# Experts' logits with the gate weights as the stationary operand, a quarter of the dimensions in each of four column tiles

## The chip, the cores and the metric

One kernel runs on one core of a Trainium2 chip. The metric is the device time of one execution in microseconds (us); for the kernel before it is the median of three runs. The engines are named as the profile names them: PE is TensorE's matmuls and PEld its weight loads, DVE is VectorE, ACT is ScalarE, POOL is GpSimd, SP is SyncE, which here only issues DMAs.

## The reference, cut to what matters

```
x  = attention(q, k, v)            # 4 x 8 heads x 576 x 64, window of 128
x  = (s * relu(x @ w_in)**2 + b) @ w_out            # 2304 tokens, 512 -> 2048 -> 512
logits = x @ w_gate                                 # 512 -> 8 experts
noise_scale = log1p(exp(x @ w_noise))               # 512 -> 8
noisy  = logits + noise_scale * noise
top2   = the two largest of each row; weights = softmax over those two
out[token] += weight * (relu(x[token] @ w1[e]) @ w2[e])   # for each of its two experts e
```

The change concerns the two small products `x @ w_gate` and `x @ w_noise`, which the kernel computes together as 16 logits a token.

## The kernel before, in words

The tokens go through the first network in T1 = 6 tiles of TOK1 = 384 (BLK1 = 3 blocks of 128). Each tile is worked in C1 = 16 slots `c`, and LAG = 2 further ones. In slot `c` TensorE makes the first product of chunk `c` (L1309 to L1311: 12 matmuls of 384 columns, since each product of fp32r parts is high by high, low by high, high by low) and the second product of chunk `c - 2` (9 matmuls of 512 columns). The beats of the attention of the next tile stand between these products: `scores` (L1256, L1257), `transposes` (L1277) and every fourth beat `weigh_values` (L1290), whose stationary operand has 64 columns, so that the two heads of a pair write to partitions 0 to 63 and 64 to 127 of `o_bank`.

The routing of tile t - 1 is laid into the slots of tile t, in an order written out by hand for each engine. `route_slot` is TensorE's side: the finished `x2` is transposed in slots 0 to 2 (L1328), ScalarE copies it to `x2T` (L690), in slot 5 come the logits (L1335), in slot 10 (9 in the last tile) the ranks (L1342). The logits of a tile are 3 blocks by 4 quarters of the 512 dimensions: for each, 128x128 of `x2T` is stationary and the 16 columns of `w_route` are moving, and the four quarters add up in PSUM. All of this is plain fp32; the profile records each fp32 product as two weight loads and two matmuls, so 12 products are 24 records.

ScalarE takes the softplus of the noise logits at the end of its slot 6, and VectorE chooses the two experts in its slot 7 (`choose`, L925 to L943). The same engines split the weights into high and low parts (ScalarE L666, VectorE L894) two rounds ahead through two staging buffers which SyncE fills. Tile 5's routing is done inside `first_tile` of the experts, with the logits behind the first product of chunk 1 and the ranks behind that of chunk 3; there TensorE writes the logits to `misc[1]`. After that come eight experts, each a tile of 384 rows and then blocks of 128 rows as many as it has tokens for.

Semaphores carry all order: `x2T_ready` counts the copied blocks, `lg_ready` the finished logits of a tile, `mask_ready` the choices, and `const_in` the small constants, which every engine awaits before its first tile.

Of the kernel before, what the change touches and what calls it, by code (L numbers as in the profile page):

```python
# [13 lines left out]
P = 128  # L14
# [35 lines left out]
VS = 3  # L50
SROUNDS = C1 + (T1 - 1) * (C1 // 2) + C2
NOWHERE = float(1 << 20)
SCALE = D ** -0.5
NEG = 1.0e9
EPS = 1.0e-9
# [48 lines left out]
def build(nc, a, out):  # L104
# [8 lines left out]
    with ctx:  # L113
# [10 lines left out]
        x2 = sb("x2", [P, BLK1, RW], F32)  # L124
        x2T = sb("x2T", [P, KD, TOK1], F32)
        sb_scale = sb("sb_scale", [P, 2], F32)
        w_route = sb("w_route", [P, KD, 2 * E], F32)
        noise = sb("noise", [P, NBLK, E], F32)
        before = sb("before", [P, P], BF16)
        ones = sb("ones", [P, P], BF16)  # L130
# [58 lines left out]
        with actx:  # L189
# [26 lines left out]
        spare = x2T[:].rearrange("p k n -> p (k n)")  # L216
        tile_no, inside, below, y_no = [
            spare[:, i * G * E:(i + 1) * G * E].rearrange("p (g e) -> p g e", g=G) for i in range(4)]
        fetched = spare[:, 0:BLK2 * DM].rearrange("p (b d) -> p b d", b=BLK2)
        hidden = relu[:].rearrange("p r n -> p (r n)")[:, 0:F2]  # L220
        gb_hi = g_hi[:].rearrange("p r n -> p (r n)")[:, 0:F2]
# [46 lines left out]
        x2_copied = sem("x2_copied")  # L268
        x2_turned = sem("x2_turned")
        x2T_ready = sem("x2T_ready")  # L270
        lg_ready = sem("lg_ready")
        z_exp = sem("z_exp")
        soft = sem("soft")
# [42 lines left out]
        b_out_done = sem("b_out_done")  # L316

        STEPS = 22
        CONSTS = 10
        WHOLE_AB = T1 * C1  # L320
        EARLY_LOADS = SROUNDS // EARLY * 32

# [48 lines left out]
        with nc.Block(no_gpsimd_drain=True) as block:  # L371
            @block.sync
            def _(sp):
# [16 lines left out]
                for hp in range(HP):  # L390
# [1 line left out]
                load_v(0)  # L392
                sp.dma_start(seam_f, a["seam"]).then_inc(seam_in, 16)
                load_v(1)
                consts = ((sb_scale, "scale_bias"), (w_route, "w_route"), (noise, "noise"),
                                 (before_f, "before"), (iota_e, "iota_e"), (region, "region"),
                                 (iota_g, "iota_g"), (edge, "edge"), (token, "token"),
                                 (row_no, "row_no"))
# [197 lines left out]
            def _(act):  # L596
# [91 lines left out]
                def copy_x2T(t, j, of):  # L688
                    act.wait_ge(x2_turned, t * BLK1 + j + 1)
                    act.activation(x2T[:, :, j * P:(j + 1) * P], of[:].rearrange("p (k n) -> p k n", k=KD),  # L690
                                   ACT.Copy).then_inc(x2T_ready, 1)

                def softplus(t, lg):
                    act.wait_ge(lg_ready, t + 1)
                    act.activation(z[:], lg[:, 0:BLK1 * 2 * E].rearrange("p (b e) -> p b e", b=BLK1)[:, :, E:],
                                   ACT.Exp).then_inc(z_exp, 1)
                    act.wait_ge(z_exp, t + 1)
                    act.activation(z[:], z[:], ACT.Ln, bias=one[:, 0:1]).then_inc(soft, 1)
# [37 lines left out]
                for t in range(T1):  # L736
                    for c in range(C1 + LAG):
                        if t >= 1 and c == 0:
                            copy_out(t - 1)
                        if t >= 1 and 1 <= c <= BLK1:  # L740
                            copy_x2T(t - 1, c - 1, o_bank)
                        if t == T1 - 1 and c == C1 + 1:
                            round_rows(0)
                        if t >= 1 and c != C1 and round_at(t, c) is not None:
                            r, _, p, use = round_at(t, c)
                            round_weights(r, p, use)
                        if c < C1:
                            relus(t, c)
                        if 1 <= c <= C1:
                            round_g(t, c - 1)  # L750
                        if beat_at(t, c) is not None:
                            beat(beat_at(t, c))
                        if (t == 0 or c == C1) and round_at(t, c) is not None:
                            r, _, p, use = round_at(t, c)
                            round_weights(r, p, use)
                        if t >= 1 and c == 6:
                            softplus(t - 1, o_bank)
                        if t >= 1 and c == 8:
                            second_weight(t - 1)
                def tile(e, lo, more, other, later):  # L760
# [21 lines left out]
                def first_tile():  # L782

                    def relu_of(c):
                        act.wait_ge(h2_ready, c + 1)
                        if c >= GR:
                            act.wait_ge(chunk2_used, c - GR + 1)
                        act.activation(g_hi[:, c % GR, :], h_bank[c % 2][:, 0:TOK2], ACT.Relu).then_inc(gh2_ready, 1)

                    copy_out(T1 - 1)  # L790
                    round_later(0, 0, C2)
                    relu_of(0)
                    for j in range(BLK1):
                        copy_x2T(T1 - 1, j, misc[j])
                    round_later(0, 1, C2 + 1)
                    relu_of(1)
                    round_later(0, 2, C2 + 2)
                    round_later(0, 3, C2 + 3)
                    softplus(T1 - 1, misc[1])
                    relu_of(2)  # L800
                    second_weight(T1 - 1)
                    for c in range(3, C2):
                        relu_of(c)
                        if c < C2 - 1:
                            round_later(0, c + 1, C2 + c + 1)
                    act.wait_ge(table_ready, 1)
                    round_block(0, h_bank[0])
                    round_rows(1)
# [18 lines left out]
            def _(dve):  # L827
# [92 lines left out]
                def choose(t, logits_at):  # L920

                    link, step = chain(t, 0)
                    lg = logits_at[:, 0:BLK1 * 2 * E].rearrange("p (b e) -> p b e", b=BLK1)[:, :, 0:E]
                    dve.wait_ge(soft, t + 1)
                    link(dve.tensor_tensor(noisy[:], z[:], noise[:, t * BLK1:(t + 1) * BLK1, :], ALU.mult))  # L925
                    link(dve.tensor_tensor(noisy[:], noisy[:], lg, ALU.add))
                    for j in range(BLK1):
                        done = dve.max(top[:, j, :], noisy[:, j, :])
                    link(done)
                    dve.tensor_tensor(gap[:], top[:, :, 1], top[:, :, 0], ALU.subtract).then_inc(gap_ready, 1)  # L930
                    for j in range(BLK1):
                        done = dve.max_index(top_at[:, j, :], top[:, j, :], noisy[:, j, :])
                    link(done)
                    link(dve.tensor_copy(top_f[:], top_at[:, :, 0:2]))
                    for k in range(2):
                        done = dve.tensor_tensor(hot[:, k], iota_e[:],
                                                 top_f[:, :, k:k + 1].broadcast_to([P, BLK1, E]), ALU.is_equal)
                    link(done)
                    link(dve.tensor_tensor(mask[:], hot[:, 0], hot[:, 1], ALU.add))
                    link(dve.tensor_copy(earlier[:, 0, :], seen[:]))  # L940
                    link(dve.tensor_tensor(earlier[:, 1, :], earlier[:, 0, :], mask[:, 0, :], ALU.add))
                    link(dve.tensor_tensor(earlier[:, 2, :], earlier[:, 1, :], mask[:, 1, :], ALU.add))
                    dve.tensor_tensor(seen[:], earlier[:, 2, :], mask[:, 2, :], ALU.add).then_inc(mask_ready, 1)  # L943
                    dve.wait_ge(mask_ready, t + 1)
                    return step[0]
# [293 lines left out]
            def _(pe):  # L1239
# [86 lines left out]
                def turn_x2(t, j, to):  # L1326
                    for k in range(KD):
                        done = pe.transpose(to[:, k * P:(k + 1) * P], x2[:, j, k * P:(k + 1) * P], ident[:])  # L1328
                    done.then_inc(x2_turned, 1)

                def logits(t, to):
                    for j in range(BLK1):
                        pe.wait_ge(x2T_ready, t * BLK1 + j + 1)
                        for k in range(KD):
                            done = pe.matmul(to[:, j * 2 * E:(j + 1) * 2 * E], x2T[:, k, j * P:(j + 1) * P],  # L1335
                                             w_route[:, k, :], start=(k == 0), stop=(k == KD - 1))
                    done.then_inc(lg_ready, 1)

                def rank(t):
# [36 lines left out]
                def route_slot(t, c):  # L1376
# [6 lines left out]
                    if c == 5:  # L1383
                        if t < T1 - 1:
                            pe.wait_ge(xl_ready, t * BLK1 + 4)
                        logits(t - 1, o_bank)
                    if c == (9 if t == T1 - 1 else 10):
                        if t < T1 - 1:
# [106 lines left out]
                def first_tile():  # L1495

                    pe.wait_ge(xl2_ready, 1)
                    for c in range(C2 + LAG):
# [10 lines left out]
                            for j in range(BLK1):  # L1509
                                turn_x2(T1 - 1, j, misc[j])  # L1510
                        if c == 1:
                            pe.wait_ge(x2T_ready, T1 * BLK1)
                            logits(T1 - 1, misc[1])
                        if c == 3:
                            rank(T1 - 1)
# [25 lines left out]
def constants():  # L1541
# [15 lines left out]
        "ident": np.eye(P, dtype=np.float32),  # L1557
        "distance": np.concatenate([distance, distance[:, 0:P]], axis=1).astype(np.float32),
        "seam": seam,
        "before": np.triu(np.ones((P, P), np.float32), 1),  # L1560
        "iota_e": np.broadcast_to(experts, (P, BLK1, E)).copy(),
        "region": np.broadcast_to(experts * N, (P, BLK1, E)).astype(np.float32),
# [7 lines left out]
def laid_out(x):  # L1570

    def by_block(v):
# [4 lines left out]
    w1 = x["moe2_w1"].reshape(E, KD, P, C2, P).transpose(2, 0, 3, 1, 4).reshape(P, E * C2, DM)  # L1577
    w_out = x["moe_w_out"].reshape(C1, P, DM).transpose(1, 0, 2)
    w2 = x["moe2_w2"].reshape(E, C2, P, DM).transpose(2, 0, 1, 3).reshape(P, E * C2, DM)
    gates = np.concatenate([x["moe2_w_gate"], x["moe2_w_noise"]], axis=1)  # L1580
    both = np.concatenate([x["moe_s"], x["moe_b"]])
    return {
        "qk": np.stack([by_block(x["q"]), by_block(x["k"])], axis=3),
# [1 line left out]
        "w_first": np.concatenate([w_in, w1], axis=1),  # L1585
        "w_second": np.concatenate([w_out, w2], axis=1),
        "scale_bias": np.broadcast_to(both, (P, 2)),
        "w_route": gates.reshape(KD, P, 2 * E).transpose(1, 0, 2),
        "noise": x["moe2_noise"].reshape(NBLK, P, E).transpose(1, 0, 2),
    }  # L1590

# [12 lines left out]
```

## Time and profile before

| what | value |
|---|---|
| time, median of 3 runs | 1074.19 us (1071.3 to 1076.55) |
| span of the profiled execution, first to last instruction | 1070.6 us |
| its own time | not listed apart from the three runs; the span lies 0.7 us under the lowest and 3.6 us under the median |
| mean granted clock of TensorE | 0.995 |
| TensorE busy with matmuls | 97% of the span |
| VectorE, ScalarE, GpSimd busy | 61%, 45%, 11% |

The shares are averages over the attention's start, the six tiles and the experts. In the timelines the first number is the start in us from the span's start and the second the duration; an "x24" is a row of merged records. The start of one matmul to the start of the next is what one costs when they follow each other; the duration includes the time in the pipeline, and overlaps with the next.

### The profile page before, as it was taken

How to read it: one execution, taken by the hardware profiler on the slowest of the kernel's cores; microseconds unless marked ns; L12 is line 12 of the kernel's file. 1: busy time of each engine (PE TensorE's matmuls, PEld its weight loads, DVE VectorE, ACT ScalarE, POOL GpSimd, SP SyncE). 2: the span in 40 equal slices, each digit the busy share in tenths (PEclk: the TensorE clock that was granted, in tenths of full speed). 3: DMA queues.
4: the chain of work that ended last, by engine and by line, in shares of the span. 5: the costliest groups of instructions: out<-in, count | busy, mean ns of one | idle time of the engine just before them, and what ended most of it. 6: DMA issues, size and time to landing. Idle time of an engine off the chain costs nothing.

```text
span 1070.6 us, 18162 instructions
## 1 busy us (share of the span) xinstructions
PE 1039.5 (97%) x5846; PEld 913.8 (85%) x5847; DVE 656.7 (61%) x1955; ACT 480.1 (45%) x988; POOL 118.1 (11%) x122
## 2 busy tenths in 40 slices
PE   5799999999999999999999999999999999999997
PEld 4588888889889888889989888888888889889896
DVE  6888767776876776764666845654545535536422
ACT  7776655565556555544445233333323323224211
POOL 0000000200010020020021111211121111111211
PEclk9899999999999999999999999999999999999999
DMA  6556744544553242222374515352523525324312
GB/s 190 161 189 199 256 148 138 190 164 152 182 172 124 84 149 89 70 99 73 111 240 138 189 60 171 97 186 71 179 82 97 194 77 174 129 77 135 112 49 99
DMA packets 76473, 147.04 MB, mean 137 GB/s; under 512 B 12012, under 2 KB 12652, under 8 KB 76272
## 3 DMA queue, kind: packets, MB, share of 16 engines
q1 hardware_dynamic: 67440, 125.91, 37.2%
q0 software_dynamic: 8960, 20.21, 5.4%
q8 instruction: 39, 0.64, 0.3%
q14 instruction: 34, 0.28, 0.1%
HBM read 125.09 MB, written 46.78 MB: 161 GB/s over the span
## 4 chain that ended last, share of the span: by engine, by line
PE 90%; DVE 3%; ACT 2%; issue 2%; DMA 1%; SPq 1%; DVEq 0%; POOL 0%; POOLq 0%; ACTq 0%
PE bank L1309 23%; PE bank L1311 23%; PE bank L1310 23%; PE bank L1452 8%; PE bank L1290 3%; PE bank L1277 2%; PE bank L1335 1%; PE bank L1256 1%; PE bank L1460 1%; PE bank L1257 1%; PE bank L1396 1%; DMA rows<-rows_scratch 1%; PE bank L1403 1%; DVE x_sc L845 1%; ACT x_sc L614 1%
## 5 line engine op out<-in xcount | busy, mean ns | idle before, releaser
L1309 PE MATMUL bank<-w_hi,g_hi 128*128 128x512 f32 x312 | 127.7, 409 | 1.2 <-DVE g_lo L1193 1.2
L1311 PE MATMUL bank<-w_hi,g_lo 128*128 128x512 f32 x312 | 122.5, 393 | 0.0
L1310 PE MATMUL bank<-w_lo,g_hi 128*128 128x512 f32 x312 | 121.9, 391 | 0.0
L672 ACT ACTIVATE relu<-bank 128x384 f32<-128x384 f32 x96 | 47.2, 491 | 164.4 <-PE bank L1311 164.3
L900 DVE SCALAR_TENSOR_TENSOR relu<-relu,sb_scale 128x384 f32<-128x384 f32 x96 | 59.3, 617 | 67.8 <-ACT relu L672 67.8
L536 POOL DMA_INDIRECT rows_scratch<-x,slot x36 | 39.3, 1091 | 511.8 <-DVE x L981 502.7
L767 ACT ACTIVATE g_hi<-bank 128x384 fp32r<-128x384 f32 x56 | 27.5, 492 | 141.5 <-PE bank L1311 141.5
L1160 DVE SCALAR_TENSOR_TENSOR g_lo<-bank,g_hi 128x384 fp32r<-128x384 f32 x56 | 31.2, 557 | 72.6 <-ACT g_hi L767 72.3
L614 ACT ACTIVATE x_sc<-x_sc,least 128x256 f32<-128x256 f32 (+1 forms) x144 | 69.9, 488 | 12.6 <-DVE least L845 12.4
L777 ACT ACTIVATE relu<-bank 128x512 f32<-128x512 f32 x34 | 20.3, 597 | 116.3 <-PE bank L1452 116.3
L845 DVE CUSTOM_DVE_ANT_0 x_sc<-bank,nbias 128x256 f32<-128x256 f32 (+1 forms) x144 | 52.9, 405 | 30.2 <-PE bank L1257 22.3
L1311 PEld LDWEIGHTS bank<-w_hi,g_lo 128*128 128x128 f32 x312 | 58.6, 188 | 13.3
L894 DVE TENSOR_TENSOR w_now_lo<-stage_a,w_now_hi 128x1024 fp32r<-128x1024 f32 x48 | 58.7, 1223 | 17.6 <-ACT w_now_hi L666 17.5
L1309 PEld LDWEIGHTS bank<-w_hi,g_hi 128*128 128x128 f32 x312 | 58.7, 188 | 12.1 <-issue 2.7
L1309 PE MATMUL bank<-x_hi,w_hi 128*128 128x384 f32 x192 | 66.0, 344 | 0.7 <-DVE x_lo L866 0.7
L1310 PEld LDWEIGHTS bank<-w_lo,g_hi 128*128 128x128 f32 x312 | 58.9, 189 | 9.0
L1309 PE MATMUL bank<-x_hi,w_now_hi 128*128 128x384 f32 x192 | 66.3, 345 | 0.0
L1309 PE MATMUL bank<-w_other_hi,g_hi 128*128 128x512 f32 x160 | 65.1, 407 | 0.1
L1193 DVE TENSOR_TENSOR g_lo<-bank,g_hi 128x512 fp32r<-128x512 f32 x34 | 23.5, 692 | 67.6 <-ACT g_hi L779 65.6
L1311 PE MATMUL bank<-x_hi,w_lo 128*128 128x384 f32 x192 | 64.8, 337 | 0.0
L1311 PE MATMUL bank<-x_hi,w_now_lo 128*128 128x384 f32 x192 | 64.8, 337 | 0.0
L1310 PE MATMUL bank<-x_lo,w_hi 128*128 128x384 f32 x192 | 64.7, 337 | 0.0
(210 smaller groups left out, 2786.5 us busy)
## 6 DMA issues: line engine op xcount, KB each, us to landing
stage_a<-in_w_first SPq DMA_DIRECT2D x92, 256.0 KB, 2.9
stage_a<-in_w_second SPq DMA_DIRECT2D x92, 256.0 KB, 3.1
qk_raw<-in_qk SPq DMA_DIRECT2D x144, 128.0 KB, 2.7
y_scratch<-in_blank SPq DMA_DIRECT2D x13, 768.0 KB, 6.2
stage_b<-in_w_first SPq DMA_DIRECT2D x28, 256.0 KB, 2.8
stage_b<-in_w_second SPq DMA_DIRECT2D x28, 256.0 KB, 3.3
rows_scratch<-in_blank SPq DMA_DIRECT2D x8, 774.0 KB, 6.7
rows<-rows_scratch SPq DMA_DIRECT2D x8, 774.0 KB, 6.7
```

The source lines that it names most:

```text
L536: pool.indirect_dma_start(out=rows_dram, out_offset=bass.IndirectOffsetOnAxis(ap=slot[:, j, k:k + 1], axis=0), in_=x2[:, j, :], in_offset= ...
L614: done = act.activation(x_sc[:, i % XS, s, 0:keys], x_sc[:, i % XS, s, 0:keys], ACT.Exp, scale=-1.0, bias=least[:, hp, s:s + 1], accum_out ...
L672: act.activation(relu[:, (t * C1 + c) % GR, :], h_bank[c % 2][:, 0:TOK1], ACT.Relu).then_inc(relu_ready, 1)
L845: done = dve.tensor_tensor_reduce(out=x_sc[:, i % XS, s, 0:keys], in0=s_of(i)[:, s * 256:s * 256 + keys], in1=nbias[:, 2 * hp + s, first:f ...
L894: dve.tensor_tensor(ring_a(1, p), stage(r % EARLY), ring_a(0, p).bitcast(F32), ALU.subtract).then_inc(w_ready, 1)
L900: dve.scalar_tensor_tensor(out=r, in0=r, scalar=sb_scale[:, 0:1], in1=r, op0=ALU.mult, op1=ALU.mult).then_inc(sq_ready, 1)
L1160: dve.scalar_tensor_tensor(out=g_lo[:, c % GR, :], in0=h_bank[c % 2][:, 0:TOK2], scalar=0.0, in1=g_hi[:, c % GR, :].bitcast(F32), op0=ALU. ...
L1290: done = pe.matmul(o_bank[s * D:(s + 1) * D, hp * P:(hp + 1) * P], v_sb[:, b % VS, hp * P + s * D:hp * P + (s + 1) * D], pT[:, hp, (2 * s ...
L1309: pe.matmul(psum, lh, rh, start=(first and n == 0), stop=False)
L1310: pe.matmul(psum, lh, rl, start=False, stop=False)
L1311: done = pe.matmul(psum, ll, rh, start=False, stop=(last and n == len(pairs) - 1))
L1452: done = pe.matmul(h_bank[half][:], x[:, k, :], w[(0, 1, 0)[m % 3]][:, cs, k * P:(k + 1) * P], start=m == 0, stop=m == 3 * KD - 1)
```

## The change

The operands of the logits change places. `w_route` gets 32 columns for each quarter of the dimensions (16 gates and 16 zeros), and is stationary; all 384 tokens of `x2T` are moving. Quarter k writes to partitions 32k to 32k + 31, that is to a column tile of its own of TensorE's array, so there are four products of 384 columns (`gate_parts`) where there were 12 of 16 columns. They leave four partial sums of the transposed logits. ScalarE copies them (128x384) over the first quarter of `x2T`; then three products with a 0/1 matrix `pick` as the moving operand add the four parts and turn them back, 16 logits for each of 128 tokens (`logits`). In the tiles `gate_parts` stands in slot 5, the copy at the head of ScalarE's slot 6, `logits` in slot 6, the softplus at the head of ScalarE's slot 7 (it was at the end of slot 6). In the experts' first tile `gate_parts` stands behind the first product of chunk 1 and `logits` behind that of chunk 2. `pick` is one more constant to load.

```diff
@@ sizes and tiles @@
+GC = P // KD
+LG = TOK1
-        w_route = sb("w_route", [P, KD, 2 * E], F32)
+        w_route = sb("w_route", [P, KD, GC], F32)
+        pick = sb("pick", [P, 2 * E], F32)
+        parts = x2T[:, 0, :]
+        parts_ready = sem("parts_ready")
+        parts_copied = sem("parts_copied")
-        CONSTS = 10
+        CONSTS = 11
@@ SyncE @@
-                consts = ((sb_scale, "scale_bias"), (w_route, "w_route"), (noise, "noise"),
+                consts = ((sb_scale, "scale_bias"), (w_route, "w_route"), (pick, "pick"), (noise, "noise"),
@@ ScalarE @@
+                def copy_parts(t, lg):
+                    act.wait_ge(parts_ready, t + 1)
+                    act.activation(parts, lg[:, 0:TOK1], ACT.Copy).then_inc(parts_copied, 1)
+
                 def softplus(t, lg):
                     act.wait_ge(lg_ready, t + 1)
-                    act.activation(z[:], lg[:, 0:BLK1 * 2 * E].rearrange("p (b e) -> p b e", b=BLK1)[:, :, E:],
+                    act.activation(z[:], lg[:, LG:LG + BLK1 * 2 * E].rearrange("p (b e) -> p b e", b=BLK1)[:, :, E:],
@@ ScalarE, the loop over tiles @@
                             copy_x2T(t - 1, c - 1, o_bank)
+                        if t >= 1 and c == 6:
+                            copy_parts(t - 1, o_bank)
+                        if t >= 1 and c == 7:
+                            softplus(t - 1, o_bank)
...
-                        if t >= 1 and c == 6:
-                            softplus(t - 1, o_bank)
@@ ScalarE, first_tile @@
                     relu_of(1)
+                    copy_parts(T1 - 1, misc[1])
                     round_later(0, 2, C2 + 2)
                     round_later(0, 3, C2 + 3)
                     softplus(T1 - 1, misc[1])
@@ VectorE, choose @@
-                    lg = logits_at[:, 0:BLK1 * 2 * E].rearrange("p (b e) -> p b e", b=BLK1)[:, :, 0:E]
+                    lg = logits_at[:, LG:LG + BLK1 * 2 * E].rearrange("p (b e) -> p b e", b=BLK1)[:, :, 0:E]
@@ TensorE @@
+                def gate_parts(t, to):
+                    pe.wait_ge(x2T_ready, t * BLK1 + BLK1)
+                    for k in range(KD):
+                        done = pe.matmul(to[k * GC:(k + 1) * GC, 0:TOK1], w_route[:, k, :], x2T[:, k, :],
+                                         start=True, stop=True)
+                    done.then_inc(parts_ready, 1)
+
                 def logits(t, to):
+                    pe.wait_ge(parts_copied, t + 1)
                     for j in range(BLK1):
-                        pe.wait_ge(x2T_ready, t * BLK1 + j + 1)
-                        for k in range(KD):
-                            done = pe.matmul(to[:, j * 2 * E:(j + 1) * 2 * E], x2T[:, k, j * P:(j + 1) * P],
-                                             w_route[:, k, :], start=(k == 0), stop=(k == KD - 1))
+                        done = pe.matmul(to[:, LG + j * 2 * E:LG + (j + 1) * 2 * E], parts[:, j * P:(j + 1) * P],
+                                         pick[:], start=True, stop=True)
                     done.then_inc(lg_ready, 1)
@@ TensorE, route_slot @@
                     if c == 5:
                         if t < T1 - 1:
                             pe.wait_ge(xl_ready, t * BLK1 + 4)
+                        gate_parts(t - 1, o_bank)
+                    if c == 6:
                         logits(t - 1, o_bank)
@@ TensorE, first_tile @@
                         if c == 1:
-                            pe.wait_ge(x2T_ready, T1 * BLK1)
+                            gate_parts(T1 - 1, misc[1])
+                        if c == 2:
                             logits(T1 - 1, misc[1])
@@ host: constants and layout @@
+        "pick": np.tile(np.eye(GC, 2 * E, dtype=np.float32), (KD, 1)),
-    gates = np.concatenate([x["moe2_w_gate"], x["moe2_w_noise"]], axis=1)
+    gates = np.concatenate([x["moe2_w_gate"], x["moe2_w_noise"], np.zeros((DM, GC - 2 * E), np.float32)], axis=1)
-        "w_route": gates.reshape(KD, P, 2 * E).transpose(1, 0, 2),
+        "w_route": gates.reshape(KD, P, GC).transpose(1, 0, 2),
```

## Rows read from the trace of the kernel before

**Rows 1.** The page: the span, TensorE's busy time, the chain by engine.

```profile
span 1070.6 us, 18162 instructions
...
PE 1039.5 (97%) x5846; PEld 913.8 (85%) x5847; DVE 656.7 (61%) x1955; ACT 480.1 (45%) x988; POOL 118.1 (11%) x122
...
PE 90%; DVE 3%; ACT 2%; issue 2%; DMA 1%; SPq 1%; DVEq 0%; POOL 0%; POOLq 0%; ACTq 0%
```

**Rows 2.** Windows, all engines: busy us (instructions) of each engine, granted clock, DMA share.

```profile
48.00:574.40 526.40, 520.77 (x3234) 469.08 (x3232) 373.75 (x1096) 301.73 (x669) 33.53 (x30) 1.00 0.47 149
574.45:577.85 3.40, 3.40 (x13) 3.40 (x13) 3.19 (x18) 0.51 (x2) 0.00 (x0) 0.50 0.84 266
```

**Rows 3.** Groups of instructions: the logits' products (count, busy us, mean ns).

```profile
L1335 PE MATMUL bank<-w_route,x2T 128*128 128x16 f32 x144 | 16.5, 259 | 0.0
```

**Rows 4.** TensorE's timeline around one stage of logits (start us, us).

```profile
167.42 0.39 PE L1311 MATMUL bank<-w_now_hi,g_lo 128*128 128x512 f32 x1
167.65 2.75 PE L1335 MATMUL bank<-w_route,x2T 128*128 128x16 f32 x24
170.25 0.36 PE L1256 MATMUL bank<-qk_hi 128*128 128x256 f32 x1
```

**Rows 5.** TensorE's timeline around one weighing of values (64 columns a product).

```profile
155.10 0.40 PE L1311 MATMUL bank<-w_now_hi,g_lo 128*128 128x512 f32 x1
155.42 1.97 PE L1290 MATMUL bank<-pT,v_sb 128*64 128x128 f32 x32
157.32 0.39 PE L1256 MATMUL bank<-qk_hi 128*128 128x256 f32 x1
157.54 0.28 PE L1257 MATMUL bank<-k_lo,qk_hi 128*128 128x256 f32 x1
157.66 0.28 PE L1256 MATMUL bank<-qk_hi 128*128 128x256 f32 x1
```

**Rows 6.** Windows of line L1290 alone: PE busy (begun so far), PEld busy (begun).

```profile
155.30:155.50 0.20, 0.08 (x2) 0.08 (x4) 1.00 0.91 236
155.30:155.62 0.32, 0.20 (x4) 0.20 (x6) 1.00 0.85 243
155.30:155.73 0.43, 0.31 (x6) 0.31 (x8) 1.00 0.90 262
```

**Rows 7.** Windows of line L1335 alone, the same columns.

```profile
167.60:167.86 0.26, 0.21 (x3) 0.22 (x3) 1.00 0.97 378
167.60:167.97 0.37, 0.32 (x4) 0.33 (x4) 1.00 0.93 360
```

**Rows 8.** ScalarE: the group of its 128x384 copies, then its timeline behind those logits.

```profile
L672 ACT ACTIVATE relu<-bank 128x384 f32<-128x384 f32 x96 | 47.2, 491 | 164.4 <-PE bank L1311 164.3
...
168.19 1.05 ACT L666 ACTIVATE w_now_hi<-stage_a 128x1024 fp32r<-128x1024 f32 x1
173.09 0.49 ACT L672 ACTIVATE relu<-bank 128x384 f32<-128x384 f32 x1 [3.85 <-PE bank L1311]
```

**Rows 9.** Timelines of the last tile: a weight's low part on VectorE, the product needing it.

```profile
529.38 1.22 DVE L894 TENSOR_TENSOR w_now_lo<-stage_a,w_now_hi 128x1024 fp32r<-128x1024 f32 x1
...
530.94 0.34 PE L1309 MATMUL bank<-x_hi,w_now_hi 128*128 128x384 f32 x1
```

**Rows 10.** Timelines of the experts' first tile: weight copies, choice, ranks.

```profile
572.43 1.99 ACT L718 ACTIVATE w_other_hi<-stage_a 128x1024 fp32r<-128x1024 f32 x2
...
575.79 0.18 DVE L925 TENSOR_TENSOR noisy<-z,noise 128x24 f32<-128x24 f32 x1
...
578.49 0.16 DVE L943 TENSOR_TENSOR seen<-earlier,mask 128x8 bf16<-128x8 bf16 x1
...
582.34 0.19 PE L1342 MATMUL bank<-mask,before 128*128 128x24 bf16 x1
```

**Rows 11.** Timelines: the last constant's issue on SyncE's queue, ScalarE just before it needs them.

```profile
38.88 0.43 SPq L421 DMA_DIRECT2D row_no<-in_row_no  x1
...
46.97 1.14 ACT L602 ACTIVATE qk_hi<-qk_raw 128x512 fp32r<-128x512 f32 x2
```

## The prediction

> **What bounds the kernel now.** I read the page first: TensorE's matmuls fill 97% of the span and 90% of the chain that ended last, so a microsecond less on TensorE is a microsecond less in the time, unless another engine is nearly as late [rows 1]. The windows by stage say the same of the stretch that the change touches: from 48 us to 574.4 us TensorE is busy for 520.8 of 526.4 us, at full clock, while VectorE has 374 and ScalarE 302 us of work [rows 2]. So the edit is priced on TensorE, and the other engines are looked at only for room.
>
> The groups of instructions give the object: 144 matmul records of logits, 16.5 us in all, six stages of 24 [rows 3]. The timeline of one stage gives its price: its first matmul starts 0.23 us after the one before, like any follower of a 512-column matmul, and the scores start 2.60 us later [rows 4]. That is 2.60 / 24 = 0.108 us a record, though each moves only 16 columns: the records follow each other evenly, each weight load beginning with the matmul before it [rows 7], so what is paid is 24 loads of 128 columns. **Old cost: 2.60 us a tile, 15.6 us in six.**
>
> There is a second cost. Behind the last stage, from 574.45 to 577.85 us, the granted clock is 0.50, the 1.2 GHz level, while the row above gives 1.00 for the half millisecond before [rows 2]. What TensorE did just before was 2.6 us of those 16-column matmuls. Half speed for 3.4 us costs about 1.7 us.
>
> **The change part by part.** Removed: 24 records, 2.60 us a tile.
>
> Added, the gates' products: four products, eight records, of 384 columns, in column tiles. The nearest rows are the weighing of values, plain fp32 too, with 64-column tiles and 128 moving columns. Four things are read from them.
>
> - Going in: 0.32 us from the last 512-column matmul to the first value matmul [rows 5] against 0.23 us [rows 4], so 0.09 us.
> - The pace: the counts of begun records go 2, 4, 6 in steps of 0.11 to 0.12 us [rows 6]. Records come in pairs, where the logits' come singly [rows 7]. I read a pair as two column tiles at work at once, and 0.11 us as the time of one record of 128 columns; 384 columns are then 0.33 us.
> - Coming out: 32 records are 16 pairs or 1.76 us, and the scores start 1.90 us after the first; then the second score product starts 0.22 us after the first, where the third follows by 0.12 [rows 5]. That is 0.14 + 0.10 = 0.24 us.
> - The weight loads now have 32 columns and lie under the matmuls, as do the 64-column ones here.
>
> No row shows four tiles. If four run at once, as two do, eight records are two waves, 0.66 us. If not more than two do, it is four waves, 1.32 us. If no two did, it is eight, 2.64 us. Both ends go into the range; I take 0.66 us, because the pairs are the only rows of column tiles there are, and nothing in them shows a tile waiting for another.
>
> The Trainium skill ("TensorEngine Tiling (Array Packing)", Key Properties) says that a change of tiling mode drains the engine; the 0.09 and 0.24 us in and out agree with it. It speaks against the change, since every tile now has two more such changes.
>
> Added, the three products with the 0/1 matrix: six records with 128-column weights and 16 moving columns, the form of the old logits, 6 x 0.108 = 0.65 us. The step from them to the next product is the same as from the old ones, and cancels.
>
> Sum for a tile: 0.09 + 0.66 + 0.24 + 0.65 = 1.64 us instead of 2.60, so 0.96 us less, and 5.8 us in six tiles. In general the sum changes by (gates' time - 1.62 us) a tile.
>
> The clock: the long run of 16-column matmuls is split into 1 us with full streaming of 384 columns and 0.65 us of the old kind, with a whole slot between. The fall came behind one of six stages of 2.6 us, and behind none of the weighings of 1.9 us after 48 us [rows 2, 5]. I take it as gone: 1.7 us less. If it stays, that term is nothing.
>
> **What costs nothing, and its cover.** The copy of the parts is a 128x384 read of PSUM on ScalarE, 0.49 us a tile by the group of such copies; behind it stands the rounding of the next weights (L666). In the tile shown ScalarE is idle for 3.85 us between that rounding and the relu [rows 8]. The copy waits for the gates, about 1 us into the old logits, so the rounding moves from 168.2 to about 169.3 us and is done at 170.4; the low part takes VectorE 1.2 us, and the weights are needed a slot (over 4 us) later. Without that cover it would be up to 1.5 us a tile. TensorE's new wait, for the copied parts, stands a whole slot behind the gates; queued behind it are only the logits and the next slot, and the copy is over 3 us early.
>
> The softplus at the head of slot 7 waits for the logits at the end of TensorE's slot 6. Behind it stands the relu of slot 7, which must wait for 12 matmuls anyway. In the last tile a rounding stands behind it too, and moves by about 0.5 us; through it VectorE's choice ends some 0.25 us later, and the low part that ran from 529.38 to 530.60 us is needed at 530.94 [rows 9]. The 0.3 us in hand just cover it; if they don't, 0.1 to 0.2 us once.
>
> In the experts' first tile the logits move behind another product. The copy of the parts pushes two weight copies, which ended at 574.4 us, and so the choice, by at most 1 us: it took from 575.79 to 578.65 and would end at 579.65. The ranks, at 582.34 before, come 0.96 + 1.7 us earlier, at 579.7 [rows 10]. That is even; bounds 0 to 0.5 us once, and I take 0.
>
> The extra constant is one more issue of about 0.43 us on SyncE's queue, and loads behind it start that much later. The last constant was issued at 38.9 us, and ScalarE is still on work that precedes its wait for them at 47 us [rows 11]: 8 us of cover, against less than half a microsecond if there were none. SyncE and GpSimd are otherwise moved past nothing.
>
> The total is -5.8 - 1.7 = -7.5 us against the span of 1070.6 us. The span lies 3.6 us below the median of the runs, and I assume the same distance after: 1074.2 - 7.5 = **1066.7 us**.
>
> **The rivals.**
>
> *Two at a time.* The gates take 1.32 us: -0.30 us a tile, -1.8 us, and with the clock -3.5: 1070.7 us. For it: pairs are all that the rows show [rows 6]. Against: with two tiles nothing but pairs was possible.
>
> *Kept in order.* If a product's second record must wait for its first, in the same tile, and nothing may pass it, then the first record of quarter 1 starts with the second of quarter 0, and so on: five waves, 1.65 us, +0.03 us a tile, +0.2 us; with the clock -1.5: 1072.7 us. Two tiles in that order would also pair up in steady state, which speaks for it; against it, the first two records of a weighing are already a pair [rows 6], and a count of 16 steps leaves the 0.14 us at the way out that the way in also shows, where 17 steps would leave nearly none [rows 5]. The Trainium skill ("TensorE: Matmul & The Clock Gate", Part 3) has the rule: matmuls start and end strictly in program order; in the same part it reports column tiles that do overlap. By the first alone this rival would be the forecast; the trace bears it out only in part.
>
> *Tiles in turn (the other side).* Four tiles ask for four streams of 384 columns at once, twice as many as the rows show. If they are served one after the other, the gates take 2.64 us, +1.02 us a tile, +6.1 us. The stage is then as long as the old one and its array three quarters empty, so I leave it the fall of the clock: 1080.3 us. It decides as soon as the gates take over 1.62 us, five waves. Against it: the two streams of the weighing run without such a loss.
>
> *A new wait.* Rounding, copy and softplus on ScalarE come later in every tile; should one of them reach TensorE with 1.5 us a tile, it is +9 us over the first case, 1075.7 us. Against it stand the idle 3.85 us [rows 8].
>
> **How the numbers follow.** Four at once 0.47, two at a time 0.22, in order 0.14, tiles in turn 0.09, a new wait 0.08. A change of 0.5%, 5.4 us, is about what a measurement of this kernel can tell from none, as the three runs lie 5 us apart; the bound is 1068.8 us. The first case lies 2 us beyond it, so with the scatter of a median and a clock that may still fall I give it three quarters: 0.35, and the second adds 0.04. Slower takes half of the tiles in turn and a third of the new wait, and something for what I have not seen: 0.10. The rest, 0.51, is within 0.5%. The range reaches from 1064, the first case with its scatter, to 1076, which holds all but the slower half of the last two cases. The first case's own range is 1064 to 1069.5 us.
>
> **What would show it.** In the timeline after: the gates' first four records together, and about 0.8 us from their first record to the scores (1.5, 1.8 or 2.8 by the rivals); six records of `pick` in 0.65 us; no window at half clock behind the last logits; no idle time of TensorE that ends with ScalarE's copy. The prediction is wrong if the gates' stage reaches 2 us, or if TensorE's busy time falls and the span doesn't.

## The result and the profile after

The changed kernel takes 1062.11 us (median of 4 runs, 1061.52 to 1062.64) where the kernel before took 1073.81 us in the same measurement (4 runs, 1071.3 to 1076.55): a ratio of 0.9887, with a 95% interval of 0.9867 to 0.9907. That is 11.7 us less. I had forecast 7.5 us less, 1066.7 us, and a range that ended at 1064; the direction held, the size did not.

The page after, which answers to [rows 1]: the span is 10.1 us shorter, TensorE is busy 9.5 us less, and its share is the same 97%. Nothing has taken its place as the bound.

```profile
span 1060.5 us, 18048 instructions
...
PE 1030.0 (97%) x5786; PEld 899.8 (85%) x5787; DVE 657.0 (62%) x1955; ACT 483.2 (46%) x994; POOL 117.0 (11%) x122
...
PE 91%; DVE 3%; ACT 2%; issue 2%; DMA 1%; SPq 0%; DVEq 0%; POOL 0%; POOLq 0%; ACTq 0%
```

TensorE's timeline after, around the stage that [rows 4] showed: the gates (L1347) and, one slot later, the products with the 0/1 matrix (L1354).

```profile
167.05 0.40 PE L1324 MATMUL bank<-w_now_hi,g_lo 128*128 128x512 f32 x1
167.38 0.85 PE L1347 MATMUL bank<-x2T,w_route 128*32 128x384 f32 x8
168.16 0.39 PE L1269 MATMUL bank<-qk_hi 128*128 128x256 f32 x1
168.38 0.28 PE L1270 MATMUL bank<-k_lo,qk_hi 128*128 128x256 f32 x1
168.50 0.28 PE L1269 MATMUL bank<-qk_hi 128*128 128x256 f32 x1
...
173.35 0.74 PE L1354 MATMUL bank<-pick,x2T 128*128 128x16 f32 x6
173.93 0.42 PE L1322 MATMUL bank<-x_hi,w_now_hi 128*128 128x384 f32 x1
174.19 0.34 PE L1323 MATMUL bank<-x_lo,w_now_hi 128*128 128x384 f32 x1
174.36 0.34 PE L1324 MATMUL bank<-x_hi,w_now_lo 128*128 128x384 f32 x1
```

The way in costs 0.33 us instead of the usual 0.23, the gates 0.78 us up to the scores, the way out another 0.10, and the second step 0.58 us: 0.10 + 0.78 + 0.10 + 0.58 = 1.56 us, where the forecast had 1.64 and the old stage 2.60.

The windows of the gates' line alone (begun matmul records in the first bracket, begun weight loads in the second) show the two waves: four records at once, nothing more for a third of a microsecond, then four more.

```profile
167.30:167.45 0.15, 0.07 (x4) 0.07 (x8) 1.00 1.05 410
167.30:167.70 0.40, 0.32 (x4) 0.16 (x8) 1.00 0.84 323
167.30:167.80 0.50, 0.42 (x8) 0.16 (x8) 1.00 0.73 279
```

The window after, all engines, behind the last logits, where [rows 2] had 0.50: the granted clock is 1.00.

```profile
569.40:572.80 3.40, 3.40 (x18) 3.03 (x18) 3.12 (x19) 1.09 (x4) 0.00 (x0) 1.00 0.70 205
```

A window as long as the first of [rows 2] can't tell one such stretch of half clock from none: 3.4 us at half clock in 526 us still gives 1.00. In 140 us they give 0.99. So the six stages are looked at in three windows, TensorE alone, first in the kernel before, whose third window holds the one fall of [rows 2], and then in the changed kernel:

```profile
160.00:300.00 140.00, 139.11 (x868) 1.00 0.52 166
300.00:440.00 140.00, 139.15 (x907) 1.00 0.36 116
440.00:585.00 145.00, 144.77 (x819) 0.99 0.38 126
...
160.00:300.00 140.00, 139.04 (x877) 1.00 0.55 173
300.00:440.00 140.00, 139.06 (x879) 1.00 0.37 112
440.00:585.00 145.00, 144.69 (x816) 1.00 0.41 132
```

Both parts of the forecast are thus seen, and nearly at their size, in this pair of profiled executions. What they don't show is why the runs differ by more than the spans do.

### The profile page after: what moved, and what is told of

It reads as the page before. It is cut to its first block, busy times and chain, and to the rows that moved or that the text cites. A ratio compares the mean times of both kernels' runs of the same rounds, so it can differ in the third digit from the quotient of the medians.

```text
span 1060.5 us, 18048 instructions
## 1 busy us (share of the span) xinstructions
PE 1030.0 (97%) x5786; PEld 899.8 (85%) x5787; DVE 657.0 (62%) x1955; ACT 483.2 (46%) x994; POOL 117.0 (11%) x122
## 4 chain that ended last, share of the span: by engine, by line
PE 91%; DVE 3%; ACT 2%; issue 2%; DMA 1%; SPq 0%; DVEq 0%; POOL 0%; POOLq 0%; ACTq 0%
PE bank L1322 24%; PE bank L1324 23%; PE bank L1323 23%; PE bank L1473 8%; PE bank L1303 3%; PE bank L1290 2%; PE bank L1269 1%; PE bank L1481 1%; PE bank L1270 1%; PE bank L1417 1%; PE bank L1424 1%; DVE x_sc L858 1%; ACT x_sc L620 1%; PE bank L1341 1%; ACT qk_hi L608 0%
## 5 line engine op out<-in xcount | busy, mean ns | idle before, releaser
L620 ACT ACTIVATE x_sc<-x_sc,least 128x256 f32<-128x256 f32 (+1 forms) x144 | 69.9, 488 | 12.1 <-DVE least L858 11.7
```

The source lines that it names most:

```text
L620: done = act.activation(x_sc[:, i % XS, s, 0:keys], x_sc[:, i % XS, s, 0:keys], ACT.Exp, scale=-1.0, bias=least[:, hp, s:s + 1], accum_out ...
```

## The experiments

**Theory A:** the clock falls (its granted share drops to half) behind the long run of 16-column products in a different number of the six stages in each execution, and the profiled execution of the kernel before happened to have one fall where most have more. **Rival B:** the spread of the kernel before is scatter elsewhere, and its median only happens to lie high. The other runs settle what the stage itself costs: whether four column tiles work at once, in what order, and what is left.

### The kernel before, again

No edit. Expected:

> The kernel before once more, unchanged, so that each of its runs shows its own span and mean clock. Theory A (the fall of the clock behind the long run of 16-column products comes a different number of times in each execution, and each fall costs about 1.6 us): the runs differ by steps of about 1.6 us, and each such step goes with about 0.0016 of mean clock (3.4 us at half clock in 1071); the slowest runs have the lowest clocks, and the median run has two falls or three where the profiled one had one. Rival B (the spread of the kernel before is scatter of transfers in the experts): spans differ by several us at the same mean clock of 0.995.

It took 1075.97 us (12 runs, 1070.83 to 1077.81); the 23 runs of the kernel before beside it had a median of 1075.62. The windows of the profiled execution, TensorE alone, 5 us behind each of the six stages of logits (busy us and instructions, clock, DMA share, GB/s):

```profile
169.20:174.20 5.00, 5.00 (x24) 0.66 0.81 257
258.10:263.10 5.00, 5.00 (x24) 0.66 0.79 244
349.70:354.70 5.00, 5.00 (x32) 1.00 0.30 98
440.30:445.30 5.00, 5.00 (x24) 0.68 0.09 19
522.00:527.00 5.00, 5.00 (x20) 0.66 0.31 105
579.60:584.60 5.00, 5.00 (x20) 0.66 0.88 276
```

Five of the six have a fall, where the profile that I predicted from had one [rows 2]. 0.66 over 5 us is 3.4 us at half clock, as there. What one fall costs can be read in the first of these tiles, from the first record of the logits to the ranks: 31.19 us here, with a fall, and 29.60 us in the earlier profile, without one, so 1.6 us (TensorE's timelines, first this execution, then the earlier one, whose logits start at 167.65 [rows 4]).

```profile
166.63 2.75 PE L1335 MATMUL bank<-w_route,x2T 128*128 128x16 f32 x24
197.82 0.19 PE L1342 MATMUL bank<-mask,before 128*128 128x24 bf16 x1
...
197.25 0.19 PE L1342 MATMUL bank<-mask,before 128*128 128x24 bf16 x1
```

This execution's span is 1074.5 us and its time 1076.26; the other's span was 1070.6. The 47 runs of the unchanged kernel that list their mean clock (these 12, and those taken beside the runs below) go with it:

| mean clock | runs | time, us | median |
|---|---|---|---|
| 0.997 | 6 | 1069.84 to 1071.17 | 1070.6 |
| 0.994 to 0.995 | 8 | 1071.11 to 1074.28 | 1072.0 |
| 0.991 to 0.993 | 8 | 1073.20 to 1075.92 | 1074.1 |
| 0.988 to 0.990 | 25 | 1075.62 to 1078.17 | 1076.3 |

A straight line through them has 0.81 us for each 0.001 of mean clock, and a correlation of -0.96. So nearly all of the spread is the clock's, and rival B falls. Expected had been two or three falls in the median run; by the clock there are four or five (0.997 less 0.0016 for each gives 0.989 to 0.991). This count is good to about one: the mean clock also holds stretches at half clock ahead of the tiles and at the end, and the profiled executions with no fall behind their stages list 0.996 to 0.999.

### The old products in two halves

```diff
-                def logits(t, to):
+                def logits(t, to, half):
...
-                    for j in range(BLK1):
-                        pe.wait_ge(x2T_ready, t * BLK1 + j + 1)
-                        for k in range(KD):
+                    pe.wait_ge(x2T_ready, t * BLK1 + BLK1)
+                    for m in range(half * 6, half * 6 + 6):
+                        j, k = m // KD, m % KD
...
                     if c == 5:
-                        logits(t - 1, o_bank)
+                        logits(t - 1, o_bank, 0)
+                    if c == 6:
+                        logits(t - 1, o_bank, 1)
```

The softplus moves to the head of ScalarE's slot 7, as in the changed kernel; in the experts' first tile the halves stand behind the first products of chunks 1 and 2 (not shown). Expected:

> The old logits in the old form, but half of the 24 records in slot 5 and half in slot 6 (in the experts' first tile behind chunks 1 and 2), the softplus at the head of slot 7. TensorE has the same work to the record. Theory A: stretches of 1.3 us let the clock stand, so the time falls by what the falls had cost: 2 to 4 us under the kernel before, mean clock 0.997, and runs within 1.5 us of each other. Rival B: the time of the kernel before, 1072 to 1076, with its spread.

It took 1069.48 us (5 runs, 1068.97 to 1069.64), a ratio of 0.9944 to the kernel before, interval 0.9924 to 0.9965. In the profile of this kernel, the page's groups still have all 144 records of logits, and the windows, TensorE alone, show no fall behind any of the six stages (one would give 0.99, as in the kernel before):

```profile
L1335 PE MATMUL bank<-w_route,x2T 128*128 128x16 f32 x144 | 16.9, 255 | 0.0
...
160.00:300.00 140.00, 139.10 (x869) 1.00 0.52 166
300.00:440.00 140.00, 139.14 (x902) 1.00 0.37 115
440.00:585.00 145.00, 144.77 (x830) 1.00 0.39 126
```

So 6.1 us of the median are gone with no record fewer, by cutting a run of 2.6 us into two of 1.3, and its five runs lie within 0.7 us of each other. At 1.6 us each, 6.1 us are about four falls. The straight line above gives a little less, 5.3 us: it has 1070.3 us at a mean clock of 0.997. By the ratios to the kernel before (0.9944 and 0.9887) this is about half of what the change gains, and more than the 2 to 4 us expected.

### One column tile

The 0/1 matrix then has ones in its first 16 rows only (not shown).

```diff
-                        done = pe.matmul(to[k * GC:(k + 1) * GC, 0:TOK1], w_route[:, k, :], x2T[:, k, :],
-                                         start=True, stop=True)
+                        done = pe.matmul(to[0:GC, 0:TOK1], w_route[:, k, :], x2T[:, k, :],
+                                         start=(k == 0), stop=(k == KD - 1))
```

> The changed kernel with all four quarters of the dimensions in one column tile, added up in PSUM; the copy, the three products with the 0/1 matrix (zeros below the first 32 rows) and the order are those of the changed kernel. Theory (tiles work at once): eight records in a row at 0.33 us, so 2.64 us instead of 0.66 us a tile, six times 2.0 us, and the time is 1062 + 12 = 1074 us, no better than before; the clock stays. Rival (the gain comes from the operands' change of places, not from the tiles): within 2 us of 1062.

It took 1073.01 us (10 runs, 1072.1 to 1074.55), 11 us over the changed kernel; ratio to the kernel before 0.9981, interval 0.9965 to 0.9996. TensorE's timeline of this kernel, and the windows of its gates' line (begun matmuls, begun loads):

```profile
167.99 2.77 PE L1347 MATMUL bank<-x2T,w_route 128*32 128x384 f32 x8
170.69 0.38 PE L1269 MATMUL bank<-qk_hi 128*128 128x256 f32 x1
...
167.90:168.10 0.20, 0.11 (x1) 0.11 (x2) 1.00 1.06 410
167.90:168.40 0.50, 0.41 (x2) 0.20 (x3) 1.00 0.70 266
167.90:168.75 0.85, 0.76 (x3) 0.34 (x4) 1.00 0.43 164
```

The stage takes 2.70 us up to the scores instead of 0.78, one record every 0.32 to 0.35 us; six times 1.92 us is 11.5. The rival falls: without the tiles the exchange of the operands saves TensorE no time, since the gates alone take longer than the old stage's 2.60 us. And the stage is as long as the old one, with 32 of 128 columns of the array in use, but the clock stands (0.996 to 0.999 in all ten runs). So neither the length of the stage nor the empty part of the array was enough to make the clock fall here. The old stage differs from this one in the moving columns of a record, in the size of the weight loads and in the number of records, and no run tells these apart.

### Two column tiles, in two orders

The 0/1 matrix adds the first two groups of 32 rows (not shown).

```diff
-                    for k in range(KD):
-                        done = pe.matmul(to[k * GC:(k + 1) * GC, 0:TOK1], w_route[:, k, :], x2T[:, k, :],
-                                         start=True, stop=True)
+                    for k in range(KD):          # second kernel: for k in (0, 2, 1, 3)
+                        done = pe.matmul(to[k % 2 * GC:(k % 2 + 1) * GC, 0:TOK1], w_route[:, k, :], x2T[:, k, :],
+                                         start=(k < 2), stop=(k >= 2))
```

> The changed kernel with two column tiles: quarters 0 and 2 add up in the first, 1 and 3 in the second, issued 0, 1, 2, 3. Theory (each tile takes its records one after the other, all tiles at once): four waves of 0.33 us, 1.32 us a stage, +0.66 us a tile, 1066 us. Rival (order is kept between tiles, so that only neighbours overlap): five to six waves, 1.65 to 2 us, +1 to +1.3 us a tile, 1068 to 1070 us.

> The kernel with two column tiles, the same four products, but issued 0, 2, 1, 3, so that neighbours share a tile. Theory (each tile has its own queue, and a record may start before one issued earlier for another tile): four waves as before, 1.42 us from the first record to the scores, 1066 us. Rival (records start in the order of issue): quarter 1 can't start before quarter 2 does, six waves, 2.06 us, +0.64 us a tile, 1070 us.

They took 1066.07 us (4 runs, 1063.86 to 1066.55) and 1065.62 us (5 runs, 1065.56 to 1067.31). TensorE's timeline of the second kernel, and the windows of its gates' line (begun matmuls, begun loads):

```profile
167.76 1.49 PE L1347 MATMUL bank<-x2T,w_route 128*32 128x384 f32 x8
169.18 0.39 PE L1269 MATMUL bank<-qk_hi 128*128 128x256 f32 x1
...
167.70:167.90 0.20, 0.14 (x2) 0.14 (x4) 1.00 0.95 369
167.70:168.20 0.50, 0.44 (x4) 0.24 (x6) 1.00 0.67 254
167.70:168.50 0.80, 0.74 (x6) 0.34 (x8) 1.00 0.42 159
```

Four waves of two, 1.42 us up to the scores, in either order; six times 0.64 us more than four tiles is 3.8 us, and 4.0 and 3.7 were measured (over 1062.11, and over the 1061.91 of the changed kernel below, which ran beside the second). With quarters 0, 2, 1, 3 issued in that order, in-order starts would need at least six waves. There are four, and since the records of a single tile follow each other by 0.32 us, a pair is two tiles: quarter 1 starts beside quarter 0, ahead of what was issued before it.

### The changed kernel again, and one without the 0/1 matrix

The first has no edit. In the second three transposes turn the parts back, and VectorE adds them; of its edit the diff shows these two places, and the later softplus, the calls and the constants are left out.

```diff
-                        done = pe.matmul(to[:, LG + j * 2 * E:LG + (j + 1) * 2 * E], parts[:, j * P:(j + 1) * P],
-                                         pick[:], start=True, stop=True)
+                        done = pe.transpose(to[:, j * P:(j + 1) * P], parts[:, j * P:(j + 1) * P], ident[:])
...
+                def add_parts(t, of):
+                    dve.wait_ge(lg_ready, t + 1)
+                    dve.tensor_reduce(lgs[:].rearrange("p b (e k) -> p b e k", k=1),
+                                      of[:, 0:TOK1].rearrange("p (b k e) -> p b e k", b=BLK1, k=KD)[:, :, 0:2 * E, :],
+                                      AX.X, ALU.add).then_inc(summed, 1)
```

> The changed kernel once more, unchanged, beside the next one on the same chip. Theory A (no fall of the clock is left behind the logits): 1062 us, all runs within 1.5 us, mean clock 0.996 or more in each. Rival B (the narrow runs of the first measurement were chance): a spread of several us like that of the kernel before.

> The changed kernel without the 0/1 matrix: the copied parts are turned back by three transposes, one record each instead of two, and VectorE adds the four parts of each logit at the head of its slot 7; the softplus reads that sum, behind the rounding of g in ScalarE's slot 7. Theory (what is left of the second step is six weight loads of 128 columns at 0.1 us): three loads less, 0.3 us a tile, 1.8 us in six: 1060.3 us. Rival (the sum and the later softplus move VectorE's choice, and the last tile's weights have only 0.35 us in hand): the same as the changed kernel, 1062, or above.

The changed kernel took 1061.91 us (6 runs, 1061.0 to 1062.36), mean clock 0.995 to 0.999: nearly as narrow as the first time. One run's 0.995 lies under the 0.996 that was expected of each, and its time of 1062.03 us is no longer than the others'. The other took 1060.94 us (6 runs, 1059.7 to 1062.26), 1.0 us less where 1.8 was expected; the ranges overlap, so this is a small gain at best. Its timeline, TensorE's, shows the step at 0.25 us instead of 0.58, and, in the experts, a wait that the changed kernel's execution did not have:

```profile
173.88 0.49 PE L1363 MATMUL bank<-ident,x2T 128*128 128x128 f32 x3
174.13 0.42 PE L1331 MATMUL bank<-x_hi,w_now_hi 128*128 128x384 f32 x1
...
609.04 0.66 PE L1432 MATMUL bank<-ident,rows 128*128 128x128 f32 x4 [0.99 <-DMA rows<-rows_scratch]
```

In this execution 1.0 us of the lead of 1.6 us gained in the tiles was spent at the experts' first block, whose rows had not landed. The kernel before waited 0.3 us for the same rows in its profile, the changed one not at all; whether the faster version meets this wait every time isn't settled by one profile.

## Why the prediction was wrong

**The step that failed is the size of the clock's term.** I wrote that the clock fell behind one of six stages, took that fall as gone, and put down 1.7 us. One profiled execution is one draw: the next had five falls, and 25 of the 47 runs of the unchanged kernel have a mean clock of 0.990 or less, which is what four falls or more give. What the falls cost in the median is up to 6.1 us, by the split products against the kernel before beside them. In the measurement of the result, where the kernel before took 1073.81 us, it is 4.3 us (less 1069.48, which comes from the other measurement). The mechanism and the price of one fall were right (1.6 us measured, for 3.4 us at half clock); their number was not.

The sign was on the table. The span of the profiled execution lay 3.6 us under the median of the runs, and I carried this distance over to the changed kernel as if it were launch time. The later runs list both: time less span is 1.7 to 1.9 us in each of them (1062.43 and 1060.5, 1076.26 and 1074.5). The remaining 1.8 us of the distance is about the price of one fall more in the median than in this execution, and runs 5 us apart were for the most part steps of the clock, which I took for measurement.

**The stage was right, and a little better than taken.** Four at once came out as taken, in two waves; in, out and second step cost 1.56 us against 1.64. The first rank of the experts' first tile stands at 573.62 us, 8.7 us earlier than in [rows 10], while the weighing of [rows 5] stands 0.3 us earlier (at 155.08, below). Of these 8.4 us 1.6 is the one fall, and 6.8 us the six tiles: 1.1 us each against 0.96. The rows of the stage itself account for 1.04 of it (2.60 less 1.56); where in the tiles the rest of about 0.1 us lies isn't shown. Against the split products, which have no fall either, the changed kernel is 7.4 us faster, against a forecast of 5.8; the 0.6 us beyond the tiles' 6.8 lies within the ranges of the runs. So of the 4.2 us by which the change of 11.7 was missed, 2.6 us is the clock (4.3 less the forecast's 1.7), about 1 us the tiles, and 0.6 us is left to the scatter of the runs.

The spans of the two profiles, 10.1 us apart, hold one thing more: the ranks are 8.7 us earlier, so 1.3 us lies behind them, in the experts, which the forecast left alone. 0.3 us of it is the wait for the first block's rows, which only the kernel before had (its timeline below). In the execution of the kernel before with five falls, the experts were as short as in the changed kernel (481.5 us from these ranks to the start of the last matmul, against 482.9 here), so it looks like scatter and not like a gain of the change.

```profile
155.08 1.97 PE L1303 MATMUL bank<-pT,v_sb 128*64 128x128 f32 x32
...
618.24 0.66 PE L1403 MATMUL bank<-ident,rows 128*128 128x128 f32 x4 [0.32 <-DMA rows<-rows_scratch]
```

One reading of the forecast was wrong without harm to its sum. It took all of the 0.24 us on the way out of column tiles for the change of mode. But behind the old logits, which have no tiles, the second score product also follows the first, at 170.25 us [rows 4], by 0.20 us, and the third by 0.12 (the kernel before, below); so 0.08 of the 0.10 us at the second product is not the tiles'. The sum holds because the products with the 0/1 matrix leave the same step behind them: 0.26 us, and then 0.17.

```profile
170.45 0.28 PE L1257 MATMUL bank<-k_lo,qk_hi 128*128 128x256 f32 x1
170.57 0.28 PE L1256 MATMUL bank<-qk_hi 128*128 128x256 f32 x1
```

**The rivals.** Two at a time and kept in order are refuted by the four records that begin together. The Trainium skill ("TensorE: Matmul & The Clock Gate", Part 3) has matmuls start strictly in program order; for these plain fp32 products in different column tiles the windows show otherwise, and the measurement decides. In the changed kernel a product's first record starts ahead of the second record of the product issued before it, and in the order 0, 2, 1, 3 a whole product starts ahead of one issued before it. Tiles in turn is what a single tile does, 1073 us; the point from which it decides, five waves, was never near. No new wait reached TensorE in the slots shown: the timeline of ScalarE after shows the copy 0.1 us behind the last gates, the rounding behind it, and still 1.29 us idle before the relu, where 3.85 us stood in [rows 8].

```profile
168.30 0.49 ACT L701 ACTIVATE x2T<-bank 128x384 f32<-128x384 f32 x1 [0.36 <-PE bank L1347]
168.68 1.05 ACT L672 ACTIVATE w_now_hi<-stage_a 128x1024 fp32r<-128x1024 f32 x1
171.02 0.49 ACT L678 ACTIVATE relu<-bank 128x384 f32<-128x384 f32 x1 [1.29 <-PE bank L1324]
```

The two tight places held. In the last tile (timelines of VectorE and TensorE after) the low part ends at 524.48 us and its product starts at 524.83, the 0.3 us in hand of [rows 9]. In the experts' first tile the choice ends at 573.31 and the ranks follow at 573.62; that lead of 0.3 us is all that is left there.

```profile
523.26 1.22 DVE L907 TENSOR_TENSOR w_now_lo<-stage_a,w_now_hi 128x1024 fp32r<-128x1024 f32 x1
...
524.83 0.33 PE L1322 MATMUL bank<-x_hi,w_now_hi 128*128 128x384 f32 x1
...
573.15 0.16 DVE L956 TENSOR_TENSOR seen<-earlier,mask 128x8 bf16<-128x8 bf16 x1
...
573.62 0.19 PE L1361 MATMUL bank<-mask,before 128*128 128x24 bf16 x1
```

## What to carry to other kernels

A single fall of the clock in a profile is a sample, not the cost: ask how many places have the same run of work before them, and what the time would be if all or none of them fell; the distance from the profiled execution to the median, and the spread of the runs, say which it is. The 16-column products here took 0.108 us a record, each with a weight load of 128 columns. It paid to let the small matrix be the stationary one and to give each part of the contraction a column tile of its own, with the parts added in 0.58 us afterwards; in one tile the same exchange paid nothing. Before rewriting such a stage, cut it in two and place the halves a slot apart: here that alone was worth about half of the gain.

## What was not expected of the hardware

Records of plain fp32 products in different column tiles begin together, two with two tiles, in both orders of issue that were run, and four with four, and those of one tile follow each other by 0.32 to 0.35 us for 384 columns. Behind a stage of 2.6 us of 16-column products the clock fell to half for 3.4 us, in one of six places in one profiled execution and in five of six in another, though TensorE was busy throughout; it did not fall behind 2.7 us of 384-column products in a quarter of the array, nor behind two runs of 1.3 us of the 16-column products. Why the same stage keeps the clock in one place of an execution and not in another stays open.
